# Two weight pieces of the first expert are split on GpSimd after the first gather instead of before the routing products

### Which function is being tuned?

```python
def _attn_ref(q, k, v, f):            # q, k, v: (4, 8, 576, 64)
    cum = np.cumsum(np.log(np.clip(f, 0.0001, 1.0)), axis=-1)
    scores = scale * np.matmul(q, k.transpose(0, 1, 3, 2))
    scores = np.where(causal, -1e9, scores + cum[:, :, :, None] - cum[:, :, None, :])
    return np.matmul(softmax(scores), v)

def _moe_ref(x, expert_emb, tau, w1, w2):   # x: (2304, 512), 8 experts, w1: (8, 512, 1024)
    logits = normalized(x) @ normalized(expert_emb).T / tau
    expert_idx = np.argmax(logits, axis=1)
    gate_w = softmax(logits)[np.arange(N), expert_idx]
    for e in range(E):
        mask = expert_idx == e
        h = np.maximum(x[mask] @ w1[e], 0.0)
        out[mask] = gate_w[mask, None] * (h @ w2[e])
    return out

def _moe2_ref(x, w1, w2, w3, w_out):        # w1..w3: (512, 768)
    return np.maximum(np.maximum(x @ w1, x @ w2), x @ w3) @ w_out
```

### What does the change do?

GpSimd's two low pieces move from the start of its part of the routing block to the end, behind the issue of the first gather. Because VectorE's pieces 2 and 3 may now be counted before GpSimd's, SyncE's load of the second product's pieces 0 and 1 waits for all four low parts (`d.QW` is 4), and the two stores stand behind those loads in SyncE's program as before.

```diff
@@ routing, block.sync
                 for q in range(2):
-                    sp.wait_ge(d.pieces_split, q + 1)
+                    sp.wait_ge(d.pieces_split, d.QW)
                     load_expert(sp, d, 0, 1, q)
                 sp.wait_ge(pos_ready, 1)
@@ routing, block.gpsimd
-                for q in range(2):
-                    pool.wait_ge(d.pieces_high, q + 1)
-                    piece_low(nc.gpsimd, d, q, *expert_piece(d, 0, 0, q))
-
                 pool.wait_ge(tile_hot_ready, 1)
                 for i in range(2):
                     nc.gpsimd.tensor_tensor(tile_token[:, :, i, :], tile_hot[:, :, :], row(token_no[:, :, i], NT),
...
                 nc.gpsimd.tensor_copy(d.token_now[:, :], d.token_at[:, 0:1]).then_inc(d.now_ready, 1)
                 pool.wait_ge(d.now_ready, 1)
                 gather_rows(nc, d)
+
+                for q in range(2):
+                    pool.wait_ge(d.pieces_high, q + 1)
+                    piece_low(nc.gpsimd, d, q, *expert_piece(d, 0, 0, q))
```

### Where does the old version spend its time?

How to read it: one execution, slowest core, us unless ns; L and a number is a source line. 1 busy time by engine, 2 the same in 40 slices (tenths; PEclk the granted TensorE clock), 3 DMA queues, 4 the chain that set the end, 5 groups by cost and what they waited for, 6 DMA issues and landing times. The chain is left out here.

```text
span 1033.5 us, 20379 instructions
## 1 busy us (share of the span) xinstructions
PE 960.5 (93%) x5312; PEld 791.9 (77%) x5313; DVE 512.4 (50%) x1183; ACT 435.9 (42%) x1040; POOL 407.4 (39%) x609
## 2 busy tenths in 40 slices
PE   5999999999999338999999999994999999999998
PEld 4676677677677227888888888873999999999996
DVE  4677687778677668834748850000432121212121
ACT  4566677677667603433333333342332221212111
POOL 5576666666667234645546553324010100000000
PEclk8899999899999768999999999996999999999999
DMA  5343634543634248635536651103320100000000
GB/s 135 76 112 80 144 86 108 120 110 84 149 80 132 78 56 248 223 106 162 189 113 209 208 184 41 41 31 104 120 72 21 41 22 12 21 21 11 21 11 31
DMA packets 44241, 98.43 MB, mean 95 GB/s; under 512 B 13992, under 2 KB 17064, under 8 KB 44208
## 3 DMA queue, kind: packets, MB, share of 16 engines
q1 hardware_dynamic: 37168, 80.17, 28.2%
q0 software_dynamic: 3440, 11.27, 3.6%
q10 hardware_dynamic: 3600, 6.56, 1.6%
HBM read 81.90 MB, written 16.08 MB: 95 GB/s over the span
## 5 line engine op out<-in xcount | busy, mean ns | idle before, releaser
L668 PE MATMUL psO<-pT,v_sb 96*64 96x288 f32 (+2 forms) x576 | 129.5, 372 | 0.6 <-ACT pT L570 0.6
L343 POOL TENSOR_SCALAR decay<-cumrow,cumcol 96x96 f32<-96x96 f32 (+2 forms) x192 | 118.9, 619 | 25.0 <-DMA cumrow<-cum_dram 13.4
L540 ACT ACTIVATE prob<-negs,rowmin 96x96 f32<-96x96 f32 (+2 forms) x192 | 109.4, 570 | 38.7 <-DVE rowmin L411 36.9
L1106 POOL TENSOR_TENSOR m_h_low<-hT,m_h_high 128x512 fp32r<-128x512 f32 x50 | 79.2, 1606 | 103.4 <-ACT hT L1154 103.4
L668 PEld LDWEIGHTS psO<-pT,v_sb 96*64 96x64 f32 x576 | 76.6, 142 | 50.3 <-issue 7.9
L411 DVE CUSTOM_DVE_ANT_0 negs<-psS,decay 96x96 f32<-96x96 f32 (+2 forms) x192 | 96.3, 502 | 32.6 <-POOL decay L348 19.4
L651 PE MATMUL psT<-ident,prob 96*96 96x96 f32 x672 | 94.3, 257 | 6.1 <-DVE pT L461 5.4
L762 DVE TENSOR_TENSOR wexp_low<-raw,wexp_high 128x1024 fp32r<-128x1024 f32 x62 | 98.8, 1596 | 2.1
L1456 PE MATMUL o_psU<-x_high,wb_high 128*128 128x384 f32 x288 | 97.5, 339 | 0.0
L1458 PE MATMUL o_psU<-x_high,wb_low 128*128 128x384 f32 x288 | 96.3, 334 | 0.0
L1457 PE MATMUL o_psU<-x_low,wb_high 128*128 128x384 f32 x288 | 96.2, 334 | 0.0
(11 more groups left out here) (166 smaller groups left out, 1969.9 us busy)
## 6 DMA issues: line engine op xcount, KB each, us to landing
raw<-in_w SPq DMA_DIRECT2D x64, 512.0 KB, 4.6
qk_raw<-in_qk SPq DMA_DIRECT2D x64, 288.0 KB, 4.5
cumrow<-cum_dram SPq DMA_DIRECT2D x32, 216.0 KB, 4.1
ys_dram<-y ACTq DMA_DIRECT2D x25, 256.0 KB, 2.0
v_sb<-in_v SPq DMA_DIRECT2D x32, 144.0 KB, 2.1
x_dram<-xall SPq DMA_DIRECT2D x4, 1152.0 KB, 6.8
raw<-in_wf SPq DMA_DIRECT2D x6, 768.0 KB, 4.5
out_rows_dram<-out_rows SPq DMA_DIRECT2D x18, 256.0 KB, 2.0
```

Of the source, the lines that this page charges most:

```text
L343: nc.gpsimd.tensor_scalar(decay[:, slot, 0:n], cumrow[:, p, 0:n], 1.0, cumcol[:, p, u:u + 1], ALU.mult, ALU.add).then_inc(decay_raw, 1)
L540: nc.scalar.activation(prob[:, u % 3, 0:n], negs[:, u % 3, 0:n], ACT.Exp, bias=rowmin[:, u % 3:u % 3 + 1], scale=-1.0, accum_out=rowsum[:, ...
L668: last = nc.tensor.matmul(psO[0:D, at:CW], v_sb[:, p, j, :], pT[c][:, j, at:CW], start=(j == 0), stop=(j == nj - 1))
L1106: nc.gpsimd.tensor_tensor(hl[:, half, :], hT[:, half, :], hh[:, half, :].bitcast(F32), ALU.subtract).then_inc(h_lo, 1)
```

### How fast was the old version?

| | |
|---|---|
| device time, median of 3 | 1031.05 us (1030.15 to 1032.23) |
| span of the profiled execution | 1033.5 us |
| TensorE matmul busy | 960.5 us, 93% |
| VectorE busy | 512.4 us, 50% |
| ScalarE busy | 435.9 us, 42% |
| GpSimd busy | 407.4 us, 39% |
| last attention matmuls begin | 345.90 us |
| first counting matmul of routing begins | 353.45 us |
| the experts' first transposes on TensorE begin | 377.17 us |

### Did it help?

New time over old: 1.0144, so slower.

| | before | after |
|---|---|---|
| device time, median of 4 | 1030.81 us (1030.15 to 1032.23) | 1046.80 us (1045.02 to 1049.07) |
| ratio after/before | | 1.0144, 95% interval 1.0121 to 1.0166 |
| span of the profiled execution | 1033.5 us | 1045.4 us (its own time 1047.18 us) |
| attention's last matmuls begin | 345.90 us | 343.87 us |
| TensorE matmul busy | 960.5 us | 958.0 us |

The change makes the kernel 16.0 us slower. The two spans differ by only 11.9 us because attention, which the change does not touch, happened to end 2.0 us earlier in the profiled execution of after.

What follows compares the result with a forecast made beforehand. The prediction took expert 1's weights, loaded only after the late stores, to hold up(2): 8 - 1.3 = 6.7 us late, so 1031 + 7 = 1038 us. It predicted 1037.5 us, range 1032 to 1045.

Steps and rivals of the forecast that it cites:

- What routing gains: Routing chain: GpSimd's pieces no longer hold two VectorE steps, so the first gather is issued 4.0 us earlier, near 367.9.
- That the gain comes back: Late routing: VectorE loses up to 4.5 us again beside GpSimd's moved pieces; its own pieces end between 373 and 377.2.
- The block's opening: End of routing: two loads and two stores issued on SyncE at 0.3 to 0.4 us each; experts start 1 to 2 us later.
- Expert 1's weights: Experts' block: stores land some 8 us later, weights load only then; less 1.3 us of slack, up(2) starts 6.7 us late.
- The other side: Engines hardly exclude each other, block ends near 374.7, stores land as before, up(0) 2 us early: about 1030 us; faster 0.08.

### Why was the prediction wrong?

The main cause of the measured 16.0 us (1030.81 to 1046.80; ratio 1.0144, 1.0121 to 1.0166) is SyncE's wait for all four pieces, which carries the store of the tokens' places from the idle middle of routing to the opening of the experts' block, back to back with the gate store. Both stores write one word a token. Being late, they delay first the opening of that block and then the gather issued in it. With that wait alone, and GpSimd's order as before, the kernel took 1048.53 us against 1035.18 on the same chip, 13.4 us of loss (ratio 1.0132, 1.0110 to 1.0154, which overlaps with the whole change's). With the place store alone put back ahead of the wait, the changed kernel took 1040.47 against 1035.18, and with both stores ahead of it 1038.91 against 1035.18.

**What routing gains.** The prediction had the first gather 4.0 us earlier, since GpSimd's pieces no longer hold two VectorE steps. Right: from A, the start of attention's last matmuls, its issue moved from +26.0 to +22.0 us. The Trainium skill, page "SBUF — State Buffer", section "SBUF: two separate sides", describes a port pair that a GpSimd instruction, or a VectorE instruction in a two-port mode or (against a GpSimd instruction that reads SBUF) with two inputs there, holds exclusively to its end, the other being blocked. The trace agrees: a step with two inputs that takes 0.17 us alone took 2.19 us beside GpSimd's pieces before.

**That the gain comes back.** Right, and a little more: up to 4.5 us of renewed hold were expected, and one step took 5.52 us. VectorE's pieces end 1.4 us later from A than before.

**The block's opening.** Predicted 1 to 2 us late, at 0.3 to 0.4 us for each issue. Mis-sized: 6.7 us. Of these, 1.4 are VectorE's pieces; the two loads and the place store take 1.3 us of SyncE, from 376.04 to 377.37, and the gate store 3.89 us, where it stands directly behind the place store. With the place store put ahead of the wait, the gate store took 0.43 us to issue behind the same two loads, and the block opened 3.9 us earlier from A than in the changed kernel.

**The second gather.** This is the step that failed. The prediction had no term for it: it let the late stores act on expert 1's weights only. Yet the gather of the second tile's rows is issued as the experts' block opens, and TensorE already waited 3.0 us for it before. In the kernel before, with the gate store on the way, it took 10.2 us from issue to use, in the changed kernel, with both stores on the way, 17.8 us, and with both held back until it had landed 5.3 us, though 2 MB of loads had been issued just ahead of it. In the changed kernel its own 80 packets lie from 399 to 402, just before its use at 402.26 (78 of them from 400 on), so the transfer itself was late. That adds about 7.5 us; 6.7 + 7.5 = 14.2 us is how much later TensorE turns the second tile, from A, and 13.9 us is how much longer the profiled span is behind A.

**Expert 1's weights.** Predicted to set the loss: stores landed near 394, 8 us later than before, and up(2), the third tile's first product and the first to need these weights, 6.7 us late behind 1.3 us of slack. The chain to the weights was as described, but it was not what held TensorE: expert 1's last piece was ready at 418.39, and up(2)'s first product began at 419.25. The 8 us were also mis-sized. From A the stores landed 12.7 us later (by 397.12 after, 386.40 before) and the last piece was ready 14.5 us later. With about 1 us of slack that is 13.5 us, nearly the measured loss, so a better size for this term would have brought the number out right with the wrong step behind it. With expert 1's loads freed from the wait for the stores, the changed kernel still took 1050.91 us against 1033.21. The mechanism is real, though. With both stores issued only after the second gather had landed, TensorE waited 7.1 us for the third gather and then 10.3 us for these pieces, and the kernel took 1052.15 us against 1033.21. In the changed kernel the two consequences of late stores run side by side and happen to be about equally long. Relieving the weights alone did not help; that relieving the gather alone would not help either is argued from the 1 us of slack and not shown.

**The other side.** The 1030 us case had two conditions. The engines were to exclude each other hardly, and one step was held for 5.52 us. The stores were to land when they did before, and they were issued at A + 33.0 and + 33.5 instead of + 17.4 and + 28.6. The second could not follow from the first: with no hold at all VectorE's pieces would end near A + 26.8 (an estimate, 4.0 us before the 30.8 of the kernel before), and the place store, behind the wait for them, would still be over 9 us late. The wider error is that the sum followed one consumer of the delayed transfers. The range ended at 1045, 1.8 us short.

### What carries over to other kernels?

A wait that is made stronger delays everything that stands behind it in the same engine's program, also what has nothing to do with it: here a store that used to run in idle DMA time. Before moving such a wait, list all that stands behind it, where each transfer will now run, and every load or gather that it will then meet, not only the one that waits for it by a semaphore. Put small-word transfers as early as their data allows or well away from a gather on the critical path, and if one has to be moved, look at the next gather too: with the gate store moved out of the first collision, in the kernel before, the gather two places further on took 14.0 us, and the kernel was no faster (1033.28 us against 1034.67, ratio 0.9990, 0.9963 to 1.0017).

### What did the runs show of the hardware that was not expected?

- A DMA of 2304 single words costs its issuer almost nothing alone (0.30 to 0.47 us), also behind two large loads (0.43), but 3.89, 4.12 and 4.02 us where it directly follows another such store and two large loads, in the three kernels with the wait for four pieces and both stores behind it. With 1.2 us between the two stores it was 2.67 us, and with no load just ahead of them 1.15 us. The read-back of the gates, directly behind that of the places, took 1.60 to 5.91 us. The trace shows the duration of the issue, not what held it.
- Two such stores, 18 KB together, went with a DMA share of 1.57 at 14 GB/s for the 8 us from 382 to 390. Every gather of the experts' block issued behind a word store was used only after the store had landed, as in these four: store by 386.40 and rows at 390.06; 392.38 and 396.17; 397.12 and 402.26; 415.55 and 415.76. The Trainium skill, page "DMA: Bandwidth & Descriptors", section "Queues, rings and completion order", says that a transfer's semaphore increment lands only after every earlier write of that DMA engine, across its queues. By that rule the order of these landings is what one expects, and the traces agree with it. It is not the whole of the delay: in the changed kernel the gather's own packets were recorded only from 399 to 402, 14 us and more after its issue at 384.51. In the kernel whose gate store was issued at 401.29, 77 of the 80 packets lay before 412, and the rows were used at 415.76; there the order of landing can be what held them, but no run isolates it.
- GpSimd's two pieces delay VectorE differently by place. Early in the stage, VectorE's steps took 2.32 and 2.19 us, so one seems to have got in between the pieces; late in it, a single 96x24 step took 5.52 us, past both pieces (5.52 and 5.53 in two more kernels with the late pieces). That step's record begins at 366.24, before GpSimd's pieces begin at 367.09 in the profile; what held it in that first 0.85 us stays open.
